# First expert's rows read two tiles early, the two tiles added by TensorE; one SOLU product moved

## What was changed

Of the first expert: tiles 0 to 9 are scattered as before, and the rows of expert 0 are read when those ten have landed. The last two tiles (`LATE`) are not in these rows, whose places still hold zeros. For each of the two, VectorE makes a 128x224 table of ones and zeros (a one where the token's slot is that column), and TensorE adds the tile's tokens to the turned rows by three float32 products with it. Their scatters to HBM still happen, for the other experts, but GpSimd first waits until the early rows have been read. The splitting of the first `w1` moves: one part to VectorE before its last masking, two after the last slot, one to GpSimd. The first rows are split by column blocks instead of by row tiles. The writes of the token table (`tell_tokens`) go from six ahead of the experts to one in expert 0 and two in each that follows.

Of the SOLU block: the hidden product of tile 4 stands ahead of the first output product, which moves from stage 3 to stage 4, and the split of tile 0's turned rows (`ln_hi`, `ln_lo`) stands first in stage 2 on ScalarE and VectorE.

```diff
@@ -139,6 +139,14 @@
         rows_in = sb("rows_in", [P, 2, 2, DM])
         xe = sb("xe", [P, KD, 4 * P], F32R)
         h = sb("h", [P, KF, 4 * P], F32R)
+        LATE = [NT - 2, NT - 1]
+        late_place = rows_in[:, 1].rearrange("p m d -> p (m d)")
+        columns_of = late_place[:, 0:2 * N1].rearrange("p (t n) -> p t n", t=2)
+        column_key = late_place[:, 2 * N1:3 * N1]
+        column_key_i = rows_in[:, 0].rearrange("p m d -> p (m d)")[:, 0:N1].bitcast(I32)
         def x_rows(t):
@@ -290,7 +298,8 @@
         loaded = [sem(f"loaded{i}") for i in range(NB)]
         v_loaded = [sem(f"v_loaded{i}") for i in range(NB)]
         scattered = sem("scattered")
-        scatters_issued = sem("scatters_issued")
+        key_ready = sem("key_ready")
+        columns_ready = sem("columns_ready")
         out_stored = [out_stored0, out_stored1]
@@ -431,8 +440,11 @@
                     sp.dma_start(rows_in[0:rows, i, m], slot_rows(e, m * P, rows))\
                         .then_inc(usual.rows_loaded[i][m], 16)
+            sp.wait_ge(scattered, 16 * LATE[0])
+            load_rows(0, 0)
             sp.wait_ge(scattered, 16 * NT)
-            load_rows(0, 0, [0])
+            sp.wait_ge(usual.xe_turned, usual.tiles)
             for e in range(E - 1):
                 i = e % 2
@@ -557,6 +569,7 @@
             last_keys(0)
             last_keys(1)
             own_parts(1)
+            pool.iota(column_key_i, pattern=[[1, N1]], base=-E * CAP, channel_multiplier=0).then_inc(key_ready, 1)
             pool.iota(token[:, :, 0], pattern=[[P, NT]], base=0, channel_multiplier=1).then_inc(token_ready, 1)
             pool.memset(no_token[:, :, 0], 1 << 20).then_inc(no_token_ready, 1)
             pool.memset(no_token[:].bitcast(F32)[:, :, 1], 1.0).then_inc(no_token_ready, 1)
@@ -589,9 +602,13 @@
                             pool.wait_ge(slots_zeroed, 16 * ZERO_PARTS)
                         scatter(stored)
                         stored += 1
-            for t in range(stored, NT):
+            for t in range(stored, LATE[0]):
                 scatter(t)
-            pool.sem_inc(scatters_issued, 1)
+            for m in range(usual.tiles):
+                pool.wait_ge(usual.rows_loaded[0][m], 16)
+            for t in LATE:
+                scatter(t)
+            lo_w1(pool, 0, 0, usual, parts=[3])
             def tell_tokens(ts):
@@ -601,18 +618,20 @@
                         in_=token[:, t, :], in_offset=None, bounds_check=last_row,
                         oob_is_err=False).then_inc(meta_written, 16)
-            pool.wait_ge(sorted_ready, 1)
-            pool.wait_ge(token_ready, 2)
-            pool.wait_ge(meta_cleared, 16)
-            early = NT // 2
-            tell_tokens(range(early))
+            told = 0
             for e in range(E):
                 pool.wait_ge(usual.w2_lo, e + 1)
                 if e > 0:
                     lo_w1(pool, e, e % 2, usual, parts=[2, 3])
                 for d in range(1, KD):
                     lo_w2(pool, e, e % 2, usual, d)
-                tell_tokens(range(early + e, min(early + e + 1, NT)))
+                if e == 0:
+                    pool.wait_ge(sorted_ready, 1)
+                    pool.wait_ge(token_ready, 2)
+                    pool.wait_ge(meta_cleared, 16)
+                more = min(told + (1 if e == 0 else 2), NT)
+                tell_tokens(range(told, more))
+                told = more
                 lo_w1(pool, e + 1, (e + 1) % 2, usual, parts=[0, 1])
             lo_w1(pool, E, E % 2, usual, parts=[2, 3])
@@ -655,6 +674,18 @@
             for m, rows in enumerate(g.rows):
                 reach(act, g.xe_turned, g.tiles * e + m + 1, g.at0)
                 act.activation(hi[:, :, m * P:m * P + rows], turned_rows(m, rows), ACT.Copy).then_inc(g.xe_hi, 1)
+        def first_turned(part):
+            return ps[:, XA, 0:2 * N1].rearrange("p (c n) -> p c n", c=2) if part == 0 else ps[:, XC, 0:N1].unsqueeze(1)
+        FIRST_PARTS = slice(0, 2), slice(2, KD)
+        def act_first_xe_hi(act):
+            hi, _ = halves(xe, N1)
+            for part, cs in enumerate(FIRST_PARTS):
+                act.wait_ge(usual.xe_turned, part + 1)
+                act.activation(hi[:, cs, :], first_turned(part), ACT.Copy).then_inc(usual.xe_hi, 1)
         def act_w1_hi(act, i, in_sem, in_count, hi_sem, parts=range(4)):
             act.wait_ge(in_sem, in_count)
@@ -770,13 +801,8 @@
             take_x(NT - 1)
             act_w1_hi(act, 0, usual.w1_in[0], w1_loads(0, 1), usual.w1_hi, parts=[3])
             gate_exp(len(GROUPS) - 1)
-            act_w2_hi(act, 0, usual.w2_in[0], 16, usual.w2_hi, parts=[0])
-            act_w2_hi(act, 0, usual.w2_in[0], 16, usual.w2_hi, parts=[1])
-            act.wait_ge(scattered, 16 * NT)
-            act.dma_start(rows_in[0:usual.rows[1], 0, 1], slot_rows(0, P, usual.rows[1]))\
-                .then_inc(usual.rows_loaded[0][1], 16)
-            act_xe_hi(act, 0, usual)
-            act_w2_hi(act, 0, usual.w2_in[0], 16, usual.w2_hi, parts=[2])
+            act_first_xe_hi(act)
+            act_w2_hi(act, 0, usual.w2_in[0], 16, usual.w2_hi)
             for e in range(E):
                 i, loads = e % 2, (e + 1) // 2 + 1
@@ -863,11 +889,13 @@
             def stage(n):
+                if n == 2:
+                    ln_hi(0, 0)
                 if t_in(n - 1):
                     squares(n - 1, (n - 1) % 2)
                 if t_in(n + 2):
                     m_hi(n + 2, n % 2)
-                if t_in(n - 2):
+                if t_in(n - 2) and n != 2:
                     ln_hi(n - 2, n % 2)
                 if t_in(n):
                     exps(n, n % 2)
@@ -893,6 +921,13 @@
                 dve.wait_ge(g.xe_hi, g.tiles * e + m + 1)
                 dve.tensor_tensor(lo[:, :, m * P:m * P + rows], turned_rows(m, rows),
                                   hi[:, :, m * P:m * P + rows].bitcast(F32), ALU.subtract).then_inc(g.xe_lo, 1)
+        def dve_first_xe_lo(dve):
+            hi, lo = halves(xe, N1)
+            for part, cs in enumerate(FIRST_PARTS):
+                dve.wait_ge(usual.xe_hi, part + 1)
+                dve.tensor_tensor(lo[:, cs, :], first_turned(part), hi[:, cs, :].bitcast(F32), ALU.subtract)\
+                    .then_inc(usual.xe_lo, 1)
         def dve_h_sum(dve, e, g, parts):
             for j in parts:
@@ -966,6 +1001,8 @@
             def mask_scores(t):
                 for a in range(2):
+                    if t == NT - 1 and a == 1:
+                        lo_w1(dve, 0, 0, usual, parts=[0])
                     dve.wait_ge(diag_ready, 2 * t + a + 1)
                     dve.wait_ge(scores_done, 2 * t + a + 1)
                     dve.copy_predicated(scores[:, t % 2, a], causal[:].bitcast(I32).unsqueeze(1).to_broadcast([P, HP, P]),
@@ -1034,6 +1071,10 @@
                                          op0=ALU.mult, op1=ALU.add).then_inc(rank_step, 1)
                 dve.tensor_scalar(slot_b[:, g], rank[:, g], float(CAP), BIG, ALU.is_ge, ALU.mult).then_inc(rank_step, 1)
                 dve.wait_ge(rank_step, 4 * n + 4)
+                if GROUPS[n][0] in LATE:
+                    dve.wait_ge(key_ready, 2)
+                    dve.tensor_scalar(columns_of[:, LATE.index(GROUPS[n][0])], column_key, slot_a[:, g], None, ALU.is_equal)\
+                        .then_inc(columns_ready, 1)
                 dve.scalar_tensor_tensor(out=slot[:, g], in0=slot_a[:, g], scalar=float(E * CAP), in1=slot_b[:, g],
                                          op0=ALU.add, op1=ALU.add).then_inc(slot_ready, 1)
@@ -1048,6 +1089,9 @@
             add_own(0)
             for t in range(NT):
                 b, c = divmod(t, NC)
+                if t == 4:
+                    dve.wait_ge(key_ready, 1)
+                    dve.tensor_copy(column_key, column_key_i).then_inc(key_ready, 1)
                 mask_scores(t)
                 if t == 0:
                     decay_r(1)
@@ -1072,6 +1116,9 @@
             place_tokens(len(GROUPS) - 1)
             add_picked(len(GROUPS) - 1)
+            lo_w1(dve, 0, 0, usual, parts=[1, 2])
+            dve_first_xe_lo(dve)
             dve.wait_ge(total_done, 1)
             dve.tensor_scalar(kept[:], ps[:, UB, TOT], float(CAP), None, ALU.min).then_inc(route_ready, 1)
             dve.wait_ge(route_ready, 1)
@@ -1102,9 +1149,6 @@
             dve.wait_ge(route_ready, 8)
             dve.tensor_tensor(sorted_to[:], place_a[:], place_c[:], ALU.add).then_inc(sorted_ready, 1)
-            dve.wait_ge(scatters_issued, 1)
-            lo_w1(dve, 0, 0, usual)
-            dve_xe_lo(dve, 0, usual)
             lo_w2(dve, 0, 0, usual, 0)
             def first_m_lo(signal):
@@ -1217,13 +1261,15 @@
             def stage(n):
                 i = n % 2
+                if n == 2:
+                    ln_lo(0, 0)
                 if t_in(n):
                     row_max(n, i)
                 if t_in(n + 2):
                     m_lo(n + 2, i)
                 if n <= 1:
```

(46 more changed lines are left out.)

## The program it belongs to

```python
# 1. attention with a decaying state, over the sequence
for t in range(S):
    cur = einsum('bhd,bhe->bhde', u * k[t], v[t])
    y[t] = einsum('bhd,bhde->bhe', r[t], state + cur)
    state = w * state + einsum('bhd,bhe->bhde', k[t], v[t])
x = y reshaped to 1536 x 384
# 2. each token goes to its best expert, in order of arrival
e = argmax(x @ w_gate); gate = softmax(x @ w_gate)[e]
pos = number of earlier tokens of the same expert   # kept if pos < 384
x2[token] = gate * (relu(x[token] @ w1[e]) @ w2[e])
# 3. SOLU block
h = x2 @ w_in
s = h * softmax(h)
out = ((s - mean(s)) / sqrt(var(s) + 1e-6) * g_ln) @ w_out
```

## The kernel as it stood

| | before |
|---|---|
| median of 3 runs | 338.35 us |
| the profiled execution | 340.64 us, its span 338.8 us |
| TensorE products busy (PE) | 318.0 us, 94% |
| VectorE busy (DVE) | 206.0 us, 61% |
| ScalarE busy (ACT) | 197.3 us, 58% |
| GpSimd busy (POOL) | 189.1 us, 56% |
| chain that ended last | PE 80%, DVE 6%, ACT 4%, issue 3%, DMA 3% |

### Profiler output for the unedited kernel

How to read it: one execution, slowest core, us unless ns; L and a number is a source line. 1 busy time by engine, 2 the same in 40 slices (tenths; PEclk the granted TensorE clock), 3 DMA queues, 4 the chain that set the end, 5 groups by cost and what they waited for, 6 DMA issues and landing times.

```text
span 338.8 us, 6574 instructions
## 1 busy us (share of the span) xinstructions
PE 318.0 (94%) x2390; PEld 281.5 (83%) x2390; DVE 206.0 (61%) x473; ACT 197.3 (58%) x377; POOL 189.1 (56%) x170
## 2 busy tenths in 40 slices
PE   5899999977899999999999999998999999999991
PEld 2688887853699999999999999786899999999991
DVE  4567667777545555464646556889966666666610
ACT  2578777675376758576666667455554555433520
POOL 6966597963895978879696959501111111111131
PEclk9999999999999999999999999999799999999998
DMA  9999999991994949393857593000000000000000
GB/s 128 164 281 267 250 233 239 249 393 73 261 248 173 309 130 342 106 348 133 285 182 237 190 347 116 5 1 2 1 23 25 23 25 23 23 25 23 26 34 36
DMA packets 62898, 50.65 MB, mean 150 GB/s; under 512 B 42512, under 2 KB 58256, under 8 KB 62864
## 3 DMA queue, kind: packets, MB, share of 16 engines
q1 hardware_dynamic: 58784, 45.10, 47.8%
q0 software_dynamic: 1920, 4.73, 3.8%
q10 hardware_dynamic: 2160, 0.36, 0.9%
HBM read 38.37 MB, written 11.82 MB: 148 GB/s over the span
## 4 chain that ended last, share of the span: by engine, by line
PE 80%; DVE 6%; ACT 4%; issue 3%; DMA 3%; POOL 1%; another core or an unknown queue 0%; DVEq 0%; ACTq 0%; POOLq 0%
PE ps L1256 24%; PE ps L1527 15%; PE ps L1257 11%; PE ps L1510 11%; PE ps L1387 3%; PE ps L1536 3%; PE ps L1409 3%; PE ps L1355 2%; ACT scores L718 2%; PE ps L1324 2%; PE ps L1250 1%; PE ps L1370 1%; PE ps L1382 1%; DMA wsq<-in_w_dram 1%; DMA x_slots<-w_raw,slot 1%
## 5 line engine op out<-in xcount | busy, mean ns | idle before, releaser
L482 POOL TENSOR_TENSOR w_lo<-w_raw,w_hi 128x768 fp32r<-128x768 f32 x32 | 58.5, 1855 | 20.7 <-DVE w_lo L488 20.6
L1256 PE MATMUL ps<-xe,w_hi 128*128 128x448 f32 x192 | 61.7, 377 | 0.6 <-issue 0.3
L1256 PE MATMUL ps<-h,w_hi 128*128 128x448 f32 x192 | 61.6, 377 | 0.0
L1527 PE MATMUL ps<-w_hi,h 128*128 128x384 f32 x192 | 52.8, 347 | 0.6 <-issue 0.6
L1257 PE MATMUL ps<-h,w_lo 128*128 128x224 f32 x192 | 50.8, 264 | 0.0
L1257 PE MATMUL ps<-xe,w_lo 128*128 128x224 f32 x192 | 50.7, 264 | 0.0
L629 POOL TENSOR_TENSOR rstd<-var_b,minus_half 128x1 f32<-128x1 f32 x12 | 6.8, 566 | 74.2 <-DVE var_b L1204 74.2
L1510 PE MATMUL ps<-w_hi,xe 128*128 128x512 f32 x144 | 46.4, 392 | 0.6 <-ACT xe L831 0.6
L900 DVE TENSOR_TENSOR ps<-ps,rk_in 128x448 f32<-128x448 f32 x32 | 20.2, 632 | 38.0 <-ACT rk_in L673 38.0
L1256 PEld LDWEIGHTS ps<-xe,w_hi 128*128 128x128 f32 x192 | 36.0, 188 | 5.6 <-issue 2.2
L488 POOL TENSOR_TENSOR w_lo<-w_raw,w_hi 128x1024 fp32r<-128x1024 f32 x16 | 38.2, 2412 | 0.0
(11 more groups left out here) (153 smaller groups left out, 629.0 us busy)
## 6 DMA issues: line engine op xcount, KB each, us to landing
w_raw<-in_moe_w_dram SPq DMA_DIRECT2D x15, 1536.0 KB, 7.5
x_slots<-zeros SPq DMA_DIRECT2D x6, 768.0 KB, 5.6
rk_in<-in_r_dram SPq DMA_DIRECT2D x12, 192.0 KB, 5.4
rk_in<-in_k_dram SPq DMA_DIRECT2D x12, 192.0 KB, 6.4
v_in<-in_v_dram SPq DMA_DIRECT2D x12, 192.0 KB, 5.8
out_dram<-zeros SPq DMA_DIRECT2D x1, 2304.0 KB, 12.8
w_raw<-in_moe_w_dram SPq DMA_DIRECT2D x3, 512.0 KB
rows_in<-x_slots SPq DMA_DIRECT2D x8, 192.0 KB, 8.1
```

The lines of the kernel that those rows point to most:

```text
L482: eng.tensor_tensor(w1_lo[:, :, cols], w1_raw[:, i, :, cols], w1_hi[:, :, cols].bitcast(F32), ALU.subtract).then_inc(g.w1_lo, 1)
L1256: pe.matmul(ps[:, bank, 0:2 * n], w_hi, x[:, c, 0:2 * n], start=first, stop=False, skip_group_check=True)
L1527: last = pe.matmul(ps[:, OB + i, 0:DM], ht[:, f, i * P:(i + 1) * P], wt[:, f, :], start=(f == 0 and z == 0), stop=(f == KF - 1 and z == 2))
```

## Timing with the edit

New time over old: 0.9871, so faster.

The changed kernel takes 334.63 us (median of 4 runs, 333.22 to 335.37), the kernel before 338.86 us (4 runs); the ratio is 0.9871, with a 95% interval of 0.9823 to 0.9918. That is 4.2 us faster, where 7.8 us were forecast.

What follows compares the result with a forecast made beforehand. The prediction took TensorE, busy 94% of the span, to bound the kernel. Its terms, 4.5 - 0.3 + 3.6 = 7.8 us, gave 330.6 us; it predicted 330.8 us, range 329.0 to 333.5.

Steps and rivals of the forecast that it cites:

- The early start, 4.5 us less 0.3 us of extra work: First expert: products start near 84.5 us instead of 89.11, 4.5 us gained; table, extra work and iota cost 0.3 us.
- Each piece has some microseconds until it is needed: Experts: GpSimd's token writes and splits, about 15 us of each 15.9 us expert, are tight but have some microseconds' slack.
- The waits of 1.3 and 0.6 us in the SOLU block: SOLU block: TensorE's waits before turning tile 1 (1.28 us) and before the first output product (0.60 us) both close.
- 1.7 us for the output product at the lower clock: SOLU block: first output product took 5.93 us, the next 4.19, as the clock fell after idling; 1.7 us gained.
- the doubt, that the clock might fall elsewhere: SOLU block: the clock drop may move elsewhere instead of vanishing, leaving about 332.5 us; no chance given.
- The strongest way to a slower kernel, GpSimd behind in seven experts: Experts: two token writes each delay GpSimd, TensorE waits about 1.5 us in seven experts, 341 us; slower by over 0.5%: 0.02.

## Looking back

### Why the prediction was right on the direction and wrong on the size

The main cause of the shortfall is a collision in the first expert that the prediction did not look for. The rows of the first expert do come early, and its products start some 3.9 us sooner, but GpSimd's moved weight split then runs at the same time as a small VectorE operation of the routing sums (`chosen`) and stretches it from 0.24 to 1.88 us. VectorE's first low part of the hidden values h comes late by that, and TensorE waits 2.1 us at its seventh block of products; without the collision 0.5 us of that wait are left. With the same split 3.2 us later on GpSimd, so that the two don't overlap, `chosen` took 0.23 us, the wait fell to 0.5 us and the kernel took 331.4 us instead of 334.7. The second cause is the 1.7 us that the prediction took for a slow output product in the SOLU block, most of which was an accident of the one profile that it read.

Point by point:

- *The early start, 4.5 us less 0.3 us of extra work.* Right in mechanism and nearly in size. In six profiles with the early rows and nothing moved in what VectorE and GpSimd do for them, the first product starts at 82.9 to 84.1 us. In the kernel before, profiled a second time, it starts at 87.53 us, and in that kernel with the SOLU edits alone, which leave this stage as it was, at 87.29 us. The gain is 3.9 us by the middles of the two (87.4 less 83.5). The 89.11 us that the prediction subtracted from contain a 1.4 us wait of ScalarE that a second profile of the same kernel did not have; its own start of 84.5 us was a microsecond too late, and the two errors nearly cancel.
- *"Each piece has some microseconds until it is needed."* This was argued for GpSimd's work alone, and as far as it goes it held: no wait of TensorE in the experts names GpSimd, and with both token writes per expert the experts took 129.1 us against 128.5 to 128.9 before, once the collision was away. VectorE was put at nothing, without a reason, and so was what a GpSimd split does to a VectorE operation beside it. Before, it did the routing sums while the rows were on their way; now the rows are there first, and the sums and a weight split stand between VectorE and the first products' results. That failed step is worth 2.1 us: 1.6 us by the collision and 0.5 us by the queue.
- *The waits of 1.3 and 0.6 us in the SOLU block.* Right. They are in the program's order, they were in all four profiles with that order, and both edits are needed to remove them: with the split alone moved the block took 112.47 us, with the product alone 111.44 us. The block took 112.3 us ordinarily and 110.0 us in every profile with both edits and an undisturbed clock, 2.3 us less.
- *1.7 us for the output product at the lower clock.* Wrong as a term of the sum. A second profile of the unchanged kernel, with the same two waits ahead of the same product, had the clock at full and took 4.42 us for it instead of 5.93; so did the kernel with the early rows alone. Only about 0.2 us of the 1.7 belong to the waits (4.42 against 4.19). The prediction named the doubt, that the clock might fall elsewhere, but gave that case 332.5 us and its own sum 330.6, and the range reached only to 333.5.
- *The strongest way to a slower kernel, GpSimd behind in seven experts.* It did not happen: the loss is in the first expert, and TensorE's wait there is for VectorE.

The sum with what the runs measured: 3.9 us from the start, less 2.1 us for the wait, and 2.3 us from the SOLU block, give 4.1 us; the measured medians differ by 4.2 us. That the two agree to 0.1 us is in part luck, since the collision was shorter in three of six profiles (with a wait of 1.3 us instead of 2.1 where nothing filled it), the starts spread over 1.2 us, and the 1.5 us of a fall of the clock in the first expert, seen in one of the changed kernel's two profiles, stand nowhere in the sum. Against the forecast 7.8 us (4.2 + 3.6), 2.1 us are the wait, 1.3 us the SOLU block's clock, and 0.3 us the start.

Two versions beat both kernels: 331.4 us (0.977 of the time before, 0.9732 to 0.9808) with GpSimd's first split behind VectorE's w2 split, and 331.73 us (0.9786, 0.9744 to 0.9828) with it on VectorE. The measurement doesn't tell them apart.

### What to carry to other kernels

When a start moves forward, list what every engine used to do in the gap that closes: such work was free only because something later was awaited, and it now stands ahead of the first results. Before two engines are given work at the same time, look whether one is a VectorE operation with both inputs in SBUF and the other a GpSimd tensor operation, as here; with one after the other the same work took the kernel 3.3 us less. And before a term of a sum is taken from one profile, compare that execution's time with the median: here it was some 2 us slower, and two of the rows that the sum rested on were the reason.

### What the hardware showed that was not expected

A VectorE operation of 0.24 us ended 0.1 us after whatever GpSimd tensor operation had started before it, at 0.70, 1.07, 1.88 or 2.05 us in length. The sums of h, which have one input in PSUM, kept their 0.63 us inside GpSimd's splits (in the changed kernel at 90.14 us, with GpSimd's two w2 splits running from 88.63 to 93.33 us). The same seems to hold the other way, though no run was made for it: with the last w1 split on VectorE and the routing sums later, a GpSimd scatter issued while VectorE split w1 took 1.98 us, where the next one took 0.97 us, and in the changed kernel, where VectorE was idle then, the same scatter took 0.97 us:

```profile
79.13 2.69 DVE L494 TENSOR_TENSOR w_lo<-w_raw,w_hi 128x768 fp32r<-128x768 f32 x3
...
80.69 1.98 POOL L540 DMA_INDIRECT x_slots<-w_raw,slot  x1 [6.12 <-DMA rows_in<-x_slots]
82.97 0.97 POOL L540 DMA_INDIRECT x_slots<-w_raw,slot  x1 [0.30 <-issue]
```

The granted clock fell behind a wait of 2.1 us in one profile and stayed at full behind the same wait, 2.1 and 2.2 us, in two others. It cost about 1.5 us: 132.52 against 131.07 us for the experts, and 113.85 against 112.30 us for the SOLU block. A third fall, at the start of the SOLU block in the kernel with nine idle products added in the first expert, cost 1.6 us (111.65 against 110.03 us). Why it falls in one execution and not in the next was not settled.
